# Turning k by 32 by 32 blocks on VectorE from unit 4 on instead of unit 8

### What does this kernel compute?

```python
# q, k, v, f_logit: (B=4, H=8, S=768, D=48)
f = 1.0 / (1.0 + np.exp(-f_logit))
for t in range(S):
    state = f[:, :, t, :, None] * state + np.einsum('bhd,bhe->bhde', k[:, :, t], v[:, :, t])
    y[:, :, t] = np.einsum('bhd,bhde->bhe', q[:, :, t], state)
x = y.transpose(0, 2, 1, 3).reshape(3072, 384)
# first layer, width 1536
xn = x / np.sqrt(np.mean(x * x, axis=-1, keepdims=True) + 1e-06) * rms_g
g = xn @ w_gate
x = (g * (1.0 / (1.0 + np.exp(-g))) * (xn @ w_val)) @ w_out
# second layer, width 2048
r = np.maximum(x @ w_in, 0.0)
y = (r * r) @ w_out2
```

### What was edited?

The limit of `by_blocks` moves from unit 8 to unit 4. Units 4 to 7 are turned by `turn_blocks` on VectorE; `turn_k` on TensorE and `copy_kgn` on ScalarE are left for units 0 to 3. The counts in two waits follow. The gaps stay as they were: the turning of units 4, 5, 6 and 7 stands at gaps 28 and 29, 38 and 39, 49 and 50, 57 and 58.

```diff
         def by_blocks(u):
 
-            return u >= 2 * B
+            return u >= B
...
                 if by_blocks(u):
-                    pe.wait_ge(k_blocks, 2 * (u - 2 * B) + 2)
+                    pe.wait_ge(k_blocks, 2 * (u - B) + 2)
                 else:
                     pe.wait_ge(kgn_copied, u + 1)
...
                         elif t == 0:
-                            pe.wait_ge(kgn_copied, 2 * B)
+                            pe.wait_ge(kgn_copied, B)
```

### Where does the old version spend its time?

One profiled execution on the slowest core, in us unless ns is written; L12 is line 12 of the kernel. 1 busy time (PEld: TensorE's weight loads), 2 busy tenths in 40 slices (PEclk: granted clock), 3 DMA queues, 4 the chain that ended last, 5 costly groups with the idle time before them and its releaser, 6 DMA issues.

```text
span 936.2 us, 16704 instructions
## 1 busy us (share of the span) xinstructions
PE 923.7 (99%) x6998; PEld 768.4 (82%) x6998; DVE 506.1 (54%) x992; ACT 347.3 (37%) x623; POOL 143.7 (15%) x151
## 2 busy tenths in 40 slices
PE   8999999999999999999999999999999999999996
PEld 7998888888888888888888888888888888888885
DVE  7887768868776777687222254333343343343331
ACT  5755333324333333432233343333333332332332
POOL 1157111111211111111014431010010010010000
PEclk9999999999999999999999999999999999999999
DMA  9932321112220311200033320110200201100101
GB/s 335 335 112 72 105 93 59 59 59 93 76 99 23 128 59 59 92 2 2 1 119 100 102 84 1 37 32 1 67 1 1 68 1 34 35 1 1 34 1 36
DMA packets 34721, 61.29 MB, mean 65 GB/s; under 512 B 2640, under 2 KB 20816, under 8 KB 34640
## 3 DMA queue, kind: packets, MB, share of 16 engines
q1 hardware_dynamic: 34208, 59.88, 19.3%
q10 hardware_dynamic: 432, 0.30, 0.1%
HBM read 50.72 MB, written 9.44 MB: 64 GB/s over the span
## 4 chain that ended last, share of the span: by engine, by line
PE 94%; issue 2%; DVE 2%; DMA 1%; POOL 0%; ACT 0%; SPq 0%; DVEq 0%; POOLq 0%
PE bank L468 31%; PE bank L507 21%; PE bank L583 21%; PE bank L488 16%; PE bank L412 1%; PE bank L383 1%; PE bank L437 1%; PE bank L417 1%; PE bank L444 1%; DVE wts L852 1%; DMA fqk<-in_qkf 1%; DVE fqk L762 0%; DVE att L799 0%; DVE fqk L747 0%; PE bank L397 0%
## 5 line engine op out<-in xcount | busy, mean ns | idle before, releaser
L468 PE MATMUL bank<-xp,wts 128*128 128x512 f32 (+1 forms) x1368 | 310.1, 378 | 1.1 <-DVE xp L840 0.8
L468 PEld LDWEIGHTS bank<-xp,wts 128*128 128x128 f32 x1368 | 241.6, 188 | 47.0 <-DVE xp L840 1.0
L583 PE MATMUL bank<-xp,wts 128*128 128x512 f32 x864 | 211.4, 389 | 0.0
L507 PE MATMUL bank<-hp,wts 128*128 128x512 f32 x864 | 211.1, 389 | 0.0
L507 PEld LDWEIGHTS bank<-hp,wts 128*128 128x128 f32 x864 | 162.2, 188 | 33.7
L583 PEld LDWEIGHTS bank<-xp,wts 128*128 128x128 f32 x864 | 162.2, 188 | 33.7
L653 ACT CAST hp<-hp_raw 128x512 fp32r<-128x512 f32 (+1 forms) x172 | 104.2, 606 | 201.0 <-DVE hp_raw L918 113.1
L939 DVE TENSOR_TENSOR hp_raw<-act_out 128x512 f32<-128x512 f32 x96 | 80.8, 842 | 178.7 <-ACT act_out L729 178.7
L858 DVE TENSOR_TENSOR hp<-hp_raw,hp 128x512 fp32r<-128x512 f32 (+1 forms) x172 | 119.3, 693 | 89.5 <-ACT hp L653 89.2
L488 PE MATMUL bank<-hp,wts 128*128 128x512 f32 (+1 forms) x684 | 160.0, 378 | 0.0
L488 PEld LDWEIGHTS bank<-hp,wts 128*128 128x128 f32 x684 | 120.8, 188 | 22.8
(11 more groups left out here) (66 smaller groups left out, 558.3 us busy)
## 6 DMA issues: line engine op xcount, KB each, us to landing
fqk<-in_qkf SPq DMA_DIRECT2D x24, 512.0 KB, 5.2
vn<-in_vt SPq DMA_DIRECT2D x24, 288.0 KB, 5.4
wts_raw<-in_w SPq DMA_DIRECT2D x12, 576.0 KB, 11.4
fqk<-in_qkf SPq DMA_DIRECT2D x24, 260.0 KB, 4.0
fqk<-in_qkf SPq DMA_DIRECT2D x24, 256.0 KB, 3.2
wts_raw<-in_w SPq DMA_DIRECT2D x16, 384.0 KB, 3.5
x2d<-x2s SPq DMA_DIRECT2D x6, 768.0 KB, 5.3
xp_raw<-x2d SPq DMA_DIRECT2D x6, 768.0 KB, 4.2
```

Source lines behind the costliest of these rows:

```text
L468: mm = nc.tensor.matmul(banks[bank][:, 0:tokens.size], wts[:, slot, wpart, bass.ts(t, P)], xp[c % 2][:, xpart, t, tokens], start=(i == 0), ...
L507: mm = nc.tensor.matmul(banks[ACC2[t]][:], wts[:, 2 * j + 1, wpart, bass.ts(t, P)], hp[(N1 + m) % HS][:, hpart, :], start=(j == 0 and i == 0),
L583: mm = nc.tensor.matmul(banks[UP2[m % 4]][:], wts[:, 2 * j, wpart, bass.ts(t, P)], xp[g % 2][:, xpart, t, :], start=(i == 0), stop=(i == 3 ...
```

### How long did it take before?

| | before |
|---|---|
| median of 3 runs | 938.38 us (937.67 to 938.41) |
| profiled execution: own time, span | 937.83 us, 936.2 us |
| TensorE matmul busy | 923.7 us, 99% |
| VectorE busy | 506.1 us, 54% |
| ScalarE busy | 347.3 us, 37% |
| GpSimd busy | 143.7 us, 15% |
| mean granted TensorE clock | 0.998 of full speed |
| share of TensorE in the chain of work that ended last | 94% |

### What did the forecast say?

TensorE was taken to bound the kernel, with VectorE's ordered list nearly full from 40 to 61 us. Terms 2.4 + 0.9 + 1.5 + 0.7 - 1.1 = 4.4 us gave 942.8 us, range 940.3 to 945.5.

### Faster or slower?

The edit cost 1.3% of the run time.

| | before | after |
|---|---|---|
| median | 938.39 us (937.67 to 939.14, 4 runs) | 950.31 us (948.95 to 951.46, 4 runs) |
| ratio, 95% interval | 1 | 1.0130 (1.0117 to 1.0143) |
| profiled execution: own time, span | 937.83, 936.2 us | 949.28, 947.6 us |
| VectorE busy | 506.1 us | 525.0 us |
| TensorE matmul busy | 923.7 us | 925.4 us |

What follows compares the result with a forecast made beforehand.

Steps and rivals of the forecast that it cites:

- TensorE bounds the kernel, and VectorE is nearly full between 40 and 61 us: TensorE runs almost without a gap through the first chunk; VectorE's strictly ordered list is nearly full from 40 to 61 us.
- Saved transposes, at most 1.4 us: Units 4 to 7 drop four TensorE transposes each, 0.36 us a unit: at most 1.4 us, or 0.15%, saved.
- Unit 4 is the worst place, +2.4 us at once for the x split behind the first half of the blocks: Unit 4's first half lands between product and x split, for which TensorE already waits 0.79 us: +2.4 us.
- The late weight split, another 0.9 us: Unit 4's second half delays the weight split of 59.29 to 60.61; slack 0.45 us, so an estimated 0.9 us more.
- Unit 5, 1.5 us: Unit 5's blocks hold back the product and the state matmuls, by an estimated 1.5 us.
- Units 6 and 7, perhaps 0.7 us, since the 512-wide steps leave VectorE room: Blocks of units 6 and 7 cost perhaps 0.7 us, because the 512-wide steps leave VectorE room.
- The way to the other side: VectorE's idle stretches take up all but the first half of unit 4, 939.7 us: VectorE idle time absorbs the other blocks; saved transposes repay unit 4's first half: 939.7 us; within 0.2% had chance 0.12.
- Nothing later takes it up: The summed loss of 4.4 us stays, since TensorE is full to the end.

### Why was the prediction wrong?

The prediction was 942.8 us (940.3 to 945.5), slower by 4.4 us; the direction was right and the size was not: 950.31 us. **The main cause of the measured outcome is VectorE's added time: 19.0 us of block transposes fall into a stretch, from just ahead of unit 4's blocks to the addition of unit 7's state, in which VectorE had 16.5 us of idle time, and only 8.3 us of that were taken up. The stretch grew by the other 10.8 us: TensorE waits 9.1 us longer for VectorE, loses 3.0 us more to its clock behind two of the waits, and saves 1.4 us of transposes.** With 14 of the 16 blocks left out in each of the four units, and nothing else changed, the kernel took 936.85 us (the kernel before, run beside it, 937.72) and the loss was gone.

In what follows the product is VectorE's multiplication of gate and value in each step, the x split and the weight split are its work on the low parts of x and of the weights, and the state matmuls are TensorE's, for which the turned keys must be there.

- *TensorE bounds the kernel, and VectorE is nearly full between 40 and 61 us.* The first is right before the change. After it VectorE sets the pace from 51 to about 69 us: with 14 matmuls without use put into the first wait (and 8 into the last), the clock loss behind it was gone and TensorE was 1.5 us sooner, but VectorE's next products came at the same times as in the changed kernel, 59.11 and 65.03 us. Further on it is not so everywhere: in that same run TensorE lost its clock at unit 5, and unit 6's state matmuls came 1.75 us later.
- *Saved transposes, at most 1.4 us.* In line with the run that left out most of the blocks: 0.9 us by the medians of 936.85 and 937.72 us, with an interval of the ratio from 0.9982 to 1.0001.
- *Unit 4 is the worst place, +2.4 us at once for the x split behind the first half of the blocks.* The size is right: the wait grew from 0.79 to 3.74 us, by the half of 2.5 us and the 0.36 us of transposes that are no longer done meanwhile. It was the longest single wait, but not the worst place: unit 7 cost 3.26 us of waits and 1.5 us of clock.
- *The late weight split, another 0.9 us.* No such wait is in the trace of the changed kernel: TensorE had lost 1.5 us to its clock and came later itself. With the first wait filled and the clock held, the wait for the weight split was there, at 0.5 us.
- *Unit 5, 1.5 us.* Right in size, 1.75 us, though partly by luck: the prediction gave no working for this estimate.
- *Units 6 and 7, perhaps 0.7 us, since the 512-wide steps leave VectorE room.* **This is the step that failed first.** They cost 1.14 and 0.80 + 2.46 us, 4.4 in all. With the blocks from unit 7 on only, and none in units 4 to 6, the kernel already lost 4.9 us (942.65 against 937.72), with the same two waits. The idle time there is real, but most of it lies in the wrong place. Before the change unit 7's keys are ready at 93.93 us (the GpSimd multiplication of L948), and its state matmuls start at 100.08; in these 6.15 us VectorE is busy for 3.89, which leaves about 2.3 us of room for 5.0 us of blocks. The rows stand below this list. The long idle stretches of the wide steps lie behind that deadline: after the change VectorE still idles 3.8 us just before 119.76 us. That the deadline is what counts is read from the timelines; no run moved unit 7's state matmuls.
- *No term for the clock.* **This is the step that was missing.** After the first and the last of the waits TensorE ran at half its clock for some 3 us. By the trace that is 1.5 us at each (3.92 against 2.41 us for 18 matmuls; 1.11 and 3.41 against 0.68 and 2.33 us for the state matmuls and the nine behind them). The first was hidden, since VectorE was behind anyway; the last came in full, because from there on TensorE is the bound again: it waits no more. In the traced execution with blocks from unit 7 on only, the loss was larger, 2.8 us: 4.21 us for the same nine matmuls, and 2.77 for the next nine.
- *The way to the other side: VectorE's idle stretches take up all but the first half of unit 4, 939.7 us.* They took up 8.3 of 19.0 us.
- *Nothing later takes it up.* Right: behind 113 us TensorE has no wait in either profile.

The rows of the kernel before on the room at unit 7: the timelines of GpSimd and of TensorE,

```profile
92.64 1.29 POOL L948 TENSOR_TENSOR fqk<-fqk 128x512 f32<-128x512 f32 x1
...
100.08 0.68 PE L437 MATMUL bank<-vn,kgn 64*64 64x48 f32 x32
```

and the window between them (its length, then busy time and instructions of PE, PEld, DVE, ACT, POOL, granted clock, DMA share, GB/s):

```profile
93.93:100.08 6.15, 6.01 (x62) 4.87 (x61) 3.89 (x9) 2.32 (x5) 1.18 (x3) 1.00 0.50 171
```

The sum in the terms of the prediction, with what the profile of the changed kernel shows: 2.6 (first wait, without the 0.36 us that only lengthen it) + 1.5 (clock, which delayed TensorE there in place of the weight split) + 1.75 + 4.4 + 1.5 (clock) - 1.1 (three sets of transposes) = 10.65 us, of the 10.8 us by which the stretch grew and the 11.4 us between the spans. Of the 6.3 us between this sum and the forecast 4.4, units 6 and 7 are 3.7 and the clock, less the 0.9 us forecast for the weight split, 2.1.

Putting the x split ahead of the blocks did not help: in place of one wait of 3.74 us at unit 4 there were two of 1.21 and 2.50 us, at unit 7 one of 4.41 us in place of 0.80 and 2.46, and the kernel took 954.06 us (in which units that the change does not touch were slower as well, by some 2 us of waits). At unit 4 the order only chose who waits.

The Trainium skill, "VectorE: DVE Perf Modes", section "Rules for kernel authors", advises TensorE for a full 128x128 transpose where PSUM will do as the destination, and VectorE for 32x32 blocks. This case agrees: for the same four 128x128 tiles TensorE is held 0.36 us, while VectorE needs 16 instructions of 302 ns, 4.8 us; TensorE's way also takes a ScalarE copy of 0.59 us.

What stays open is how much the clock costs in the end; only one execution of each kernel has a trace. The spread of the changed kernel goes with it: the executions of 951.34 and 951.46 us had a mean granted clock of 0.991, those of 948.95 and 949.28 us (the traced one) of 0.993 and 0.994. A mean lower by 0.0025 is by estimate 2.4 us of a span of 948 us, about what lies between the two pairs. But with the 14 and 8 matmuls without use in the two longest waits the mean clock was 0.996 to 0.998, by estimate 4 us less lost, and the ratio to the kernel before was 1.0117 in place of 1.0130, about 1 us less, with intervals that overlap; with 28 and 18 of them the fill outlasted the waits and the kernel took 950.98 us. By these numbers most of what the clock loses in that stretch does not reach the time, but that is not shown.

### What carries over to other kernels?

Work that is moved to an engine with a low busy share costs nothing only if it fits between the moment its input is ready and the moment its result is needed, with everything that the engine's ordered list has in between; idle time behind the deadline does not count. Add up that engine's room for each place where the work lands, not over the stage: here only 8.3 us of 16.5 us of idle time were taken up by 19.0 us of added work. And when a change lets TensorE stand for a few microseconds, price the matmuls behind the wait at half clock too, but count it only where TensorE is the one that sets the pace.

### What did the runs show of the hardware?

Some rather short waits of TensorE were followed by a fall of the granted clock from 2.4 to 1.2 GHz. In the traces from 50 us on, 0.50 came after waits of 2.46 and 3.74 us in the changed kernel, of 1.86 us with 14 and 8 matmuls without use in the two longest waits, of 2.46 us with blocks from unit 7 on only, and of 2.50 and 4.41 us with the x split ahead of the blocks. The clock stayed at 1.00 after 1.75 and 1.14 us in the changed kernel, and after every other wait of up to 1.75 us in these runs. How long it stayed down differed: about 3 us after the 2.46 us in the changed kernel, and almost 6 us after the same 2.46 us with blocks from unit 7 on only, here in the windows of TensorE (the window, its length, busy time and instructions, granted clock, DMA share, GB/s):

```profile
103.00:105.00 2.00, 1.85 (x34) 0.50 0.00 0
105.00:107.00 2.00, 2.00 (x6) 0.50 0.00 0
...
108.00:109.00 1.00, 1.00 (x3) 0.50 0.00 0
```

The Trainium skill, "TensorE: Matmul & The Clock Gate", section "What's actually happening", says that the gate has two states, half and full rate, and sets them by how busy TensorE has been. The rows agree on the two states: 0.50 and 1.00, with values between only in windows that hold a change. With matmuls without use in the waits of 3.74 and 2.46 us, the granted clock stayed at 1.00 after both.
